# Attention, expert layer and gated MLP on one Trainium2 core: router and gate work moved between VectorE, ScalarE and GpSimd, gates applied by TensorE, first expert weights loaded without a wait

## Chip, cores and metric

The kernel is one program on 1 core of a Trainium2 chip. The metric is the device time of one execution in microseconds (us), lower is better. The engines are called PE (TensorE), DVE (VectorE), ACT (ScalarE), POOL (GpSimd) and SP (SyncE, which only issues DMAs here).

## The reference

Three stages follow one another on 1536 tokens (2 batches of 768) with 512 features.

```
out = decayed linear attention(q, k, v, lam)          # B=2, H=8, S=768, head 64, blocks of 64
x   = out.transpose(0, 2, 1, 3).reshape(1536, 512)
logits = x @ w_gate + modality_bias[modality_id]      # 8 experts
e_idx  = argmax(logits);  gate_w = softmax(logits)[e_idx]
x[mask_e] = gate_w * (relu(x[mask_e] @ w1[e]) @ w2[e])   # F = 1024
h = x @ w_in                                          # F = 2048
y = (h * clip(h + 3, 0, 6) / 6) @ w_out
```

## The kernel before

**Attention.** 16 steps (`NH`), n = 0 to 15: batch, pair of heads, half of the sequence; a step has three chunks of 128 positions. Steps 0 to 7 are batch 0. On PE, iteration t of one loop runs `scores(t)` (L957), `state_products(t)` (L968), then `outputs(t-1)` (L984 and L988), `logits(t-2)` (L1002) and `token_transposes(t-2)` (L1048). Odd t and even t differ a little, since the first chunk of a sequence has no state behind it. ACT scales the keys (`kd`, L450), copies the outputs (`xT`, L458) and the token rows (L464) out of PSUM and issues their store to `x_scratch` (L470). DVE masks the scores (`am`, L656) and carries the states (`st`, L671, L673). POOL scales the queries (`qsT`, L377). Each engine runs its program in order, and semaphores link them.

**Loads.** SP issues all loads of q, k, v (`qk_in` L274, `kv_in` L280; four buffers each, so load n waits until step n-4 has used its buffer), of the decay masks (`mask`, L284, built from `powers` in SBUF), of the constants (`cst`, 128 x 856 f32, L298), the gate weights, modality ids (L305) and biases (L306). Loads 4 and later stand behind all of these in SP's program. The powers of the decay are made by POOL in a chain of seven doublings (L367), the mask of the first pair by DVE (L627).

**Router of batch 0, beside the attention of batch 1.** DVE runs `token_biases` (L634 to L646) after step 5's states. It begins with three casts of constants to bf16 (L636 to L638). `logit_rows` follows at t = 9, `expert_choice` at 10, `positions` at 11, `lanes` and `expert_slots` at 12, `first_slots` and `token_ids` at 13, `gates` at 14, `sorted_gates` after 15. PE sums prefixes and sorts ids (`sort_ids`, L1032, t = 13) and gates (`sort_gates`, L1040, t = 15) with small bf16 products. POOL gathers the sorted rows of a tile of 128 tokens with an indirect DMA (L403) once the ids are known.

**Hand-over.** Four gathered tiles must be ready before the first expert product. Each is scaled by its gate (DVE L834; ACT L481 for tiles 4 and later), transposed by PE in four pieces (`sorted_transposes`, L1080, in transpose mode), and split into `x_hi` (ACT, L485) and `x_lo` (DVE, L839) for products in three fp32r passes. SP loads expert weights in pairs (`w_raw`, 512 KB each for the up part, L321, and the down part, L325). ACT copies them to `w_hi` (L498), DVE forms `w_lo` (L821). In `load_slot(0, ...)` SP stops between the up part and the down part of the first pair until the first four gathers have landed (`first_rows`, L328 to L331).

**Slots.** An expert slot is 400 token columns times one expert's weights: 8 `first_product` (L1086 to L1088) and 8 `second_product` (L1118 to L1120) on PE. Slot 0 also carries the router of batch 1 on DVE and the transposes of tiles 4 and 5, slot 1 those of tiles 6 to 11. The other slots run in a loop, then the MLP runs in three groups of 512 tokens, which ends the kernel.

Of the kernel before, what the change touches and what calls it, by code (L numbers as in the profile page):

```python
# [16 lines left out]
C_ID, C_TRI, C_ONE = 0, P, 2 * P  # L17
C_REV = 3 * P
C_KTHR = C_REV + 8
C_TRI8 = C_KTHR + 64  # L20
C_LANE = C_TRI8 + 64
C_TILE = C_LANE + P
C_COUNT = C_TILE + 16
C_TOK = C_COUNT + 16
C_SIDX = C_TOK + 32


def shape_constants(B, S, H, E, F_slot):

    T = B * S  # L30
    k_max = -(-S // F_slot)
    n_slots = B * (k_max + E - 1)
    c = np.zeros((P, C_SIDX + n_slots * E), np.float32)
    c[:, C_ID:C_ID + P] = np.eye(P)
    c[:, C_TRI:C_TRI + P] = np.triu(np.ones((P, P)), 1)
    c[:, C_ONE:C_ONE + P] = 1.0
    c[:, C_REV:C_REV + E] = E - np.arange(E)
    c[:, C_KTHR:C_KTHR + E * k_max] = np.tile(F_slot * np.arange(k_max), E)
    c[:, C_TRI8:C_TRI8 + E * E] = np.tril(np.ones((E, E))).reshape(-1)
    c[:, C_LANE:C_LANE + P] = np.arange(P) - P  # L40
# [4 lines left out]
    c[:, C_SIDX:] = np.repeat(np.arange(n_slots), E)  # L45
    return c


def build(nc, qk, kv, lam, mod_id, w_gate, mod_bias, w1, w2, w_in, w_out, cst_in, out):
# [26 lines left out]
    with ctx:  # L76
# [9 lines left out]
        tri_b = sb("tri_b", [P, P], BF16)  # L86
        one_b = sb("one_b", [P, P], BF16)
        lane_b = sb("lane_b", [P, P], BF16)
        wg = sb("wg", [P, KC, 32])
        lgT = sb("lgT", [NCH * 32, 4, P])  # L90
# [12 lines left out]
        g_part = sb("g_part", [P, 3, NTB], BF16)  # L103
        g_rest = sb("g_rest", [P, NTB])
        gate_s = sb("gate_s", [P, NTB])
# [15 lines left out]
        ge_k = sb("ge_k", [1, E, KMAX])  # L121
        slots_e = sb("slots_e", [1, E])
        n_before = sb("n_before", [1, E, E])
# [3 lines left out]
        off_e = sb("off_e", [1, E])  # L127
# [56 lines left out]
        s_pw = sem("s_pw")  # L184
        s_dbl = sem("s_dbl")
# [27 lines left out]
        s_til = sem("s_til")  # L213
        s_idp = sem("s_idp")
        s_hot = sem("s_hot")
        s_sid = sem("s_sid")
        s_xd4 = sem("s_xd4")
        s_xg = sem("s_xg")
# [49 lines left out]
        def _(sp):  # L268
# [39 lines left out]
            for n in range(4, NH):  # L308
                load_qk(n)
                load_kv(n)  # L310

            def load_weights(pairs_before, p, up, down, between=None):

                r = p % 4

# [919 lines left out]
```

## Time and profile before

| what | us |
|---|---|
| runs of before | 508.87, 507.89, 503.56; median 507.89 |
| profiled execution, whole | 503.31 |
| its span, from first to last instruction | 501.5 |
| PE busy in the span | 477.8 |
| first expert product starts at | 84.39 |
| DVE, ACT, POOL busy in the span | 260.1, 204.0, 52.3 |

All times of the rows below count from the span's start. "[3.66 <-ACT kd L450]" at a row's end means that the engine sat idle 3.66 us before it and that ACT's instruction of line 450 released it. "x12" merges twelve records of one line; an fp32 product leaves two records. A PE record's duration includes the flow through the array, so the distance between the starts of two rows tells what a product costs.

### The profile page before, as it was taken

How to read it: one execution, taken by the hardware profiler on the slowest of the kernel's cores; microseconds unless marked ns; L12 is line 12 of the kernel's file. 1: busy time of each engine (PE TensorE's matmuls, PEld its weight loads, DVE VectorE, ACT ScalarE, POOL GpSimd, SP SyncE). 2: the span in 40 equal slices, each digit the busy share in tenths (PEclk: the TensorE clock that was granted, in tenths of full speed). 3: DMA queues.
4: the chain of work that ended last, by engine and by line, in shares of the span. 5: the costliest groups of instructions: out<-in, count | busy, mean ns of one | idle time of the engine just before them, and what ended most of it. 6: DMA issues, size and time to landing. Idle time of an engine off the chain costs nothing.

```text
span 501.5 us, 7881 instructions
## 1 busy us (share of the span) xinstructions
PE 477.8 (95%) x2930; PEld 410.1 (82%) x2933; DVE 260.1 (52%) x456; ACT 204.0 (41%) x319; POOL 52.3 (10%) x65
## 2 busy tenths in 40 slices
PE   5979977999899999999999999999999999999995
PEld 2667865999899999998888888888888888888883
DVE  7475896668654444535543345455433545543331
ACT  2253526433563434425433344444334435433331
POOL 5262250005000000000000000300000030000003
PEclk9898999999999999999999999999999999999999
DMA  6995959736524233342233222423322242220002
GB/s 171 254 364 177 287 160 300 260 111 184 169 85 160 93 126 126 106 145 84 90 124 120 87 84 85 167 85 112 128 96 86 84 167 86 96 72 0 2 0 84
DMA packets 48339, 65.41 MB, mean 130 GB/s; under 512 B 4784, under 2 KB 32304, under 8 KB 48304
## 3 DMA queue, kind: packets, MB, share of 16 engines
q1 hardware_dynamic: 39840, 55.11, 33.3%
q0 software_dynamic: 1920, 6.29, 3.7%
q10 hardware_dynamic: 6544, 3.54, 2.3%
q8 instruction: 22, 0.36, 0.3%
q14 instruction: 13, 0.11, 0.1%
HBM read 58.25 MB, written 6.29 MB: 129 GB/s over the span
## 4 chain that ended last, share of the span: by engine, by line
PE 85%; DVE 7%; SPq 2%; issue 2%; DMA 1%; POOL 1%; ACT 1%; ACTq 0%; DVEq 0%
PE ps L1086 13%; PE ps L1118 13%; PE ps L1120 13%; PE ps L1088 13%; PE ps L1087 13%; PE ps L1119 13%; PE ps L988 1%; PE ps L984 1%; PE ps L957 1%; PE ps L1080 1%; DVE am L656 1%; DMA kv_in<-in_kv 1%; DVE st L673 1%; DVE tri_b L636 1%; PE ps L1048 1%
## 5 line engine op out<-in xcount | busy, mean ns | idle before, releaser
L821 DVE TENSOR_TENSOR w_lo<-w_raw,w_hi 128x1024 fp32r<-128x1024 f32 x80 | 94.6, 1222 | 64.1 <-ACT w_hi L498 64.0
L1086 PE MATMUL ps<-x_hi,w_hi 128*128 128x512 f32 (+2 forms) x320 | 120.3, 376 | 2.5 <-DVE h_lo L860 1.5
L1088 PE MATMUL ps<-x_hi,w_lo 128*128 128x512 f32 (+2 forms) x320 | 119.2, 372 | 0.0
L1087 PE MATMUL ps<-x_lo,w_hi 128*128 128x512 f32 (+2 forms) x320 | 118.8, 371 | 0.0
L498 ACT ACTIVATE w_hi<-w_raw 128x1024 fp32r<-128x1024 f32 x80 | 80.5, 1052 | 52.1 <-PE ps L1120 51.3
L912 DVE SCALAR_TENSOR_TENSOR stage<-stage,ps 128x512 f32<-128x512 f32 x48 | 33.0, 687 | 100.9 <-ACT stage L578 100.1
L578 ACT ACTIVATE stage<-ps,half 128x512 f32<-128x512 f32 x48 | 33.0, 688 | 117.3 <-PE ps L1088 117.3
L1118 PE MATMUL ps<-w_hi,h_hi 128*128 128x512 f32 x192 | 75.9, 395 | 0.0
L1120 PE MATMUL ps<-w_hi,h_lo 128*128 128x512 f32 x192 | 75.5, 393 | 0.0
L1119 PE MATMUL ps<-w_lo,h_hi 128*128 128x512 f32 x192 | 74.8, 389 | 0.0
L1086 PEld LDWEIGHTS ps<-x_hi,w_hi 128*128 128x128 f32 x320 | 60.0, 188 | 11.1 <-issue 1.7
L1088 PEld LDWEIGHTS ps<-x_hi,w_lo 128*128 128x128 f32 x320 | 60.0, 188 | 8.3
L1087 PEld LDWEIGHTS ps<-x_lo,w_hi 128*128 128x128 f32 x320 | 60.1, 188 | 8.1
L428 POOL DMA_INDIRECT out<-rows,out_ids x12 | 12.8, 1066 | 362.9 <-ACT rows L567 277.4
L1118 PE MATMUL ps<-h_hi,w_hi 128*128 128x400 f32 x128 | 43.8, 343 | 0.0
L1120 PE MATMUL ps<-h_hi,w_lo 128*128 128x400 f32 x128 | 43.8, 342 | 0.0
L1119 PE MATMUL ps<-h_lo,w_hi 128*128 128x400 f32 x128 | 43.7, 342 | 0.0
L1120 PEld LDWEIGHTS ps<-w_hi,h_lo 128*128 128x128 f32 x192 | 36.0, 188 | 8.7
L1119 PEld LDWEIGHTS ps<-w_lo,h_hi 128*128 128x128 f32 x192 | 36.1, 188 | 8.3
L1118 PEld LDWEIGHTS ps<-w_hi,h_hi 128*128 128x128 f32 x192 | 36.0, 188 | 7.6
L537 ACT ACTIVATE h_hi<-ps 128x400 fp32r<-128x400 f32 x32 | 16.1, 502 | 45.6 <-PE ps L1088 45.1
L905 DVE TENSOR_TENSOR h_lo<-stage,h_hi 128x512 fp32r<-128x512 f32 x48 | 32.9, 685 | 0.3
(149 smaller groups left out, 466.7 us busy)
## 6 DMA issues: line engine op xcount, KB each, us to landing
w_raw<-in_moe_w SPq DMA_DIRECT2D x32, 512.0 KB, 4.3
w_raw<-in_moe_w_in SPq DMA_DIRECT2D x24, 512.0 KB, 3.4
w_raw<-in_moe_w_out SPq DMA_DIRECT2D x24, 512.0 KB, 4.7
qk_in<-in_qk SPq DMA_DIRECT2D x16, 384.0 KB, 5.1
kv_in<-in_kv SPq DMA_DIRECT2D x15, 384.0 KB, 5.3
x_scratch<-stage ACTq DMA_DIRECT2D x16, 192.0 KB, 5.0
cst<-in_cst SPq DMA_DIRECT2D x1, 428.0 KB, 5.1
kv_in<-in_kv ACTq DMA_DIRECT2D x1, 384.0 KB, 4.0
```

The source lines that it names most:

```text
L498: act.activation(w_hi[p % 2][:, part, :], w_raw[p % 4][:, part, :], ACTF.Copy).then_inc(s_whi, 1)
L537: act.activation(h_hi[:, j % 4, 0:SLOT], ps[:, HB + j % 2, 0:SLOT], ACTF.Relu)\
L578: act.activation(relu6[:, j % 2, :], ps[:, HB + j % 4, :], ACTF.Relu, bias=half6[:, :], scale=SCALE6).then_inc(s_r6, 1)
L821: dve.tensor_tensor(w_lo[p % 2][:, part, :], w_raw[p % 4][:, part, :], w_hi[p % 2][:, part, :].bitcast(F32), ALU.subtract).then_inc(s_wlo, 1)
L905: dve.tensor_tensor(h_lo[:, j % 4, :], gated[:, j % 2, :], h_hi[:, j % 4, :].bitcast(F32), ALU.subtract).then_inc(s_hlo, 1)
L912: dve.scalar_tensor_tensor(gated[:, j % 2, :], relu6[:, j % 2, :], 1.0, ps[:, HB + j % 4, :], ALU.min, ALU.mult).then_inc(s_gt, 1)
L1086: pe.matmul(bank_out, sh_, mh_, start=(z == 0), stop=False)
L1087: pe.matmul(bank_out, sh_, ml_, start=False, stop=False)
L1088: ins = pe.matmul(bank_out, sl_, mh_, start=False, stop=(z == len(pairs) - 1))
L1118: pe.matmul(o, a, mv, start=(j == 0), stop=False)
L1119: pe.matmul(o, a, mvl, start=False, stop=False)
L1120: ins = pe.matmul(o, al, mv, start=False, stop=(j == n_j - 1))
```

## The change

It has these parts.

1. **Constants.** The bf16 constants come from the host as `half` (128 x 384, 16 bit), the constants of one partition as `row`; `cst` shrinks from 856 to 200 columns. The three casts on DVE go, and `token_biases` runs at t = 3.
2. **Powers.** ACT makes them, pair by pair (`pair_powers`): pairs 0 and 1 before its first keys, pairs 2 and 3 at t = 1. SP loads q, k, v of step 2 ahead of the masks, and the masks of pairs 2 and 3 only after all powers.
3. **Router.** `gates` is cut to three operations on DVE and runs at t = 12; the split of the gates in bf16 parts goes to POOL (`sorted_gate_parts`). `expert_slots` is shorter and runs at t = 13 after `token_ids`; the columns of slots go to slot 0. PE sorts gates at t = 14.
4. **Gates applied by PE.** DVE makes diagonal matrices of the gates (`diag`, 128 x 768). `sorted_transposes` is now an fp32 product of the gathered rows with the diagonal. The scaling on DVE (4 tiles) and ACT (8 tiles) goes. The first four tiles run inside the attention loop at t = 16 and 17.
5. **First weights.** `first_rows` goes: SP issues the first pairs of expert weights with no wait for the gathers.

```diff
@@ SP
             load_kv(1)
-            sp.wait_ge(s_pw, 9)
+            load_qk(2)
+            load_kv(2)
+            sp.wait_ge(s_pz, 2)
+            sp.wait_ge(s_pw, 15)
             load_mask(2)
             load_mask(3)
-            load_qk(2)
-            load_kv(2)
-            load_mask(4)
-            load_mask(5)
             sp.dma_start(cst[:, :], cst_in).then_inc(s_cst, 16)
...
             load_kv(3)
-            load_mask(6)
-            load_mask(7)
+            sp.wait_ge(s_pw, 29)
+            for h in range(4, H):
+                load_mask(h)
+            sp.dma_start(half[:, :], half_in).then_inc(s_cst, 16)
+            sp.dma_start(row[:, :], row_in).then_inc(s_cst, 16)
             sp.dma_start(mod_raw[:, :, :], mod_id.rearrange("(t p) w -> p t w", p=P)).then_inc(s_mod, 16)
...
-                if between is not None:
-                    between()
...
-            def first_rows():
-
-                for r in range(4):
-                    sp.wait_ge(s_srt[r], 16)
...
+            sp.wait_ge(s_first, 1)
+            load_slot(0, first_e)
+            load_slot(1, first_e)
@@ POOL
+            def sorted_gate_parts(b):
+                shape = [P, NTB, NTB]
+                pool.wait_ge(s_gate, b + 1)
+                pool.tensor_tensor(gate_rest[:, 0, :, :], in_tile[:, :, :],
+                                   gate[:, :].unsqueeze(2).to_broadcast(shape), ALU.mult).then_inc(s_gp, 1)
...
@@ ACT
+            def pair_powers(group):
+                for b in range(7):
+                    n = 1 << b
+                    for i in range(2):
+                        pair = 2 * group + i
+                        act.wait_ge(s_pw, 14 * group + 2 * b + i if b else 1)
+                        act.activation(powers[:, pair, P + n:P + 2 * n], powers[:, pair, P:P + n], ACTF.Copy,
+                                       scale=powers[:, pair, P + n - 1:P + n]).then_inc(s_pw, 1)
...
-                if t == NH:
+                if t == NH - 1:
                     w_hi_part(0, 0, 0, 0)
-
-            for t in range(4):
-                sorted_hi(t)
-            weigh(4)
+                if t >= NH:
+                    sorted_hi(2 * (t - NH))
+                    sorted_hi(2 * (t - NH) + 1)
@@ DVE
-                dve.tensor_copy(tri_b[:, :], cst[:, C_TRI:C_TRI + P])
-                dve.tensor_copy(one_b[:, :], cst[:, C_ONE:C_ONE + P])
-                dve.tensor_copy(lane_b[:, :], cst[:, C_LANE:C_LANE + P])
...
+            def gate_diagonals(b):
+                wide = [P, NTB, P]
                 dve.wait_ge(s_sid, 2 * b + 2)
-                dve.tensor_copy(gate_s[:, :], ps[:, BR, R_GATE:R_GATE + NTB]).then_inc(s_ids, 1)
...
+                dve.tensor_tensor(diag[:, :, :], ident.unsqueeze(1).to_broadcast(wide),
+                                  ps[:, BR, R_GATE:R_GATE + NTB].unsqueeze(2).to_broadcast(wide), ALU.mult)\
+                   .then_inc(s_diag, 1)
...
-                if t == 5:
+                if t == 3:
                     token_biases()
@@ PE
+            def sorted_transposes(t):
+                pe.wait_ge(s_diag, t // NTB + 1)
+                pe.wait_ge(s_srt[t % 4], 16 * (t // 4 + 1))
+                if t >= 2:
+                    pe.wait_ge(s_xl, t - 1)
+                for c in range(KC):
+                    ins = pe.matmul(ps[:, TB + t % 2, c * P:(c + 1) * P], rows[:, t % NTB, c * P:(c + 1) * P],
+                                    diag[:, t % NTB, :], start=True, stop=True)
+                ins.then_inc(s_st_t, 1)
...
-                if t == 15:
+                if t == 14:
                     sort_gates(0)
...
+                if t >= NH:
+                    sorted_transposes(2 * (t - NH))
+                    sorted_transposes(2 * (t - NH) + 1)
...
-            for t in range(4):
-                sorted_transposes(t)
-                keep_warm(2, BO)
+            keep_warm(3, BO)
```

On SP, the loads at the start, before (`qk_in`, `kv_in` are q, k, v of a step, `mod_raw` the modality ids):

```order
L280 DMA kv_in<-in_kv 128x768
L284 DMA mask<-powers 128x1x128 x2
L274 DMA qk_in<-in_qk 128x768
L280 DMA kv_in<-in_kv 128x768
L284 DMA mask<-powers 128x1x128 x2
L298 DMA cst<-in_cst 128x856
L300 DMA wg<-in_moe_w_gate 128x4x8
L274 DMA qk_in<-in_qk 128x768
L280 DMA kv_in<-in_kv 128x768
L284 DMA mask<-powers 128x1x128 x2
L305 DMA mod_raw<-in_moe_modality_id 128x12x2
L306 DMA biases<-in_moe_modality_bias 128x16
```

and the same place on SP after the change:

```order
L281 DMA qk_in<-in_qk 128x768
L287 DMA kv_in<-in_kv 128x768
L291 DMA mask<-powers 128x1x128 x2
L304 DMA cst<-in_cst 128x200
L306 DMA wg<-in_moe_w_gate 128x4x8
L281 DMA qk_in<-in_qk 128x768
L287 DMA kv_in<-in_kv 128x768
L291 DMA mask<-powers 128x1x128 x4
L312 DMA half<-in_half 128x384
L313 DMA row<-in_row 1x208
L314 DMA mod_raw<-in_moe_modality_id 128x12x2
L315 DMA biases<-in_moe_modality_bias 128x16
```

The loads of step 2 moved ahead of every mask; the masks of pairs 2 and 3 (four of the eight heads) moved behind those of step 3; the loads of step 4, which follow L306 before and L315 now, still stand behind the modality ids and biases.

On DVE, steps 13 to 15, before (`ids` are the sorted tokens, `ex` the exponentials of the logits, `g_part` and `gate_parts` the split gates):

```order
L722 CAST ids<-ps 128x6
L723 TENSOR_SCALAR out_ids<-ps 128x6
L656 TENSOR_TENSOR am<-ps,mask 128x3x128 x2
L671 COPY st<-ps 128x128
L673 SCALAR_TENSOR_TENSOR st<-st,powers,ps 128x128 x2
L727 TENSOR_REDUCE mx<-ex 128x6
L728 TENSOR_SCALAR mx<-mx 128x6
L729 RECIPROCAL gate<-mx 128x6
L730 CAST g_part<-gate 128x6
L731 TENSOR_TENSOR g_rest<-gate,g_part 128x6
L732 CAST g_part<-g_rest 128x6
L733 TENSOR_TENSOR g_part<-g_rest,g_part 128x6
```

and on DVE after the change, steps 12 and 13:

```order
L734 TENSOR_TENSOR in_lane<-half,lane 128x384 x2
L746 TENSOR_REDUCE mx<-ex 128x6
L747 TENSOR_SCALAR mx<-mx 128x6
L748 RECIPROCAL gate<-mx 128x6
L672 TENSOR_TENSOR am<-ps,mask 128x3x128 x2
L691 SCALAR_TENSOR_TENSOR st<-st,powers,ps 128x128 x2
L741 TENSOR_SCALAR out_ids<-ps 128x6
L742 CAST ids<-ps 128x6
L762 TENSOR_SCALAR some_e<-n_e 1x8
```

The gates moved ahead of step 13's scores, the split of them left DVE, and the ids moved ahead of the table of slots.

On PE, from the last logits of the attention to the first expert product, before (`cst` holds the identity, `rows` the gathered rows, `zeros` is the operand of products that only keep PE busy):

```order
L1002 MATMUL ps<-xT,wg 32x128 x3
L1048 MATMUL ps<-cst,xT 128x128 x3
L1080 MATMUL ps<-cst,rows 128x128 x4
L943 MATMUL ps<-zeros 128x512 x2
L1080 MATMUL ps<-cst,rows 128x128 x4
L943 MATMUL ps<-zeros 128x512 x2
L1080 MATMUL ps<-cst,rows 128x128 x4
L943 MATMUL ps<-zeros 128x512 x2
L1080 MATMUL ps<-cst,rows 128x128 x4
L943 MATMUL ps<-zeros 128x512 x2
L1086 MATMUL ps<-x_hi,w_hi 128x400
```

and after the change:

```order
L1010 MATMUL ps<-xT,wg 32x128 x3
L1057 MATMUL ps<-cst,xT 128x128 x3
L1066 MATMUL ps<-diag,rows 128x128 x8
L1010 MATMUL ps<-xT,wg 32x128 x3
L1057 MATMUL ps<-cst,xT 128x128 x3
L1066 MATMUL ps<-diag,rows 128x128 x8
L951 MATMUL ps<-zeros 128x512 x3
L1096 MATMUL ps<-x_hi,w_hi 128x400
```

Two of the four tiles moved ahead of the last logits, transposes became products with `diag`, and the products with zeros stand in one group of three.

## Rows read from the trace of the kernel before

**Rows 1.** The page, part 1: TensorE (PE), busy us (share of the span), instructions.
```profile
PE 477.8 (95%) x2930; PEld 410.1 (82%) x2933; DVE 260.1 (52%) x456; ACT 204.0 (41%) x319; POOL 52.3 (10%) x65
```

**Rows 2.** Windows: us, busy time of each engine, PEclk, DMA share, GB/s.
```profile
12.00:14.00 2.00, 2.00 (x13) 1.50 (x15) 1.33 (x4) 0.02 (x1) 0.00 (x0) 0.50 0.86 295
...
40.00:42.00 2.00, 2.00 (x23) 1.55 (x20) 0.50 (x2) 0.21 (x1) 0.10 (x1) 0.50 0.00 1
```

**Rows 3.** Timeline, 10 to 25 us: start, duration, instruction, [idle before <- releaser].
```profile
11.38 0.57 PE L968 MATMUL ps<-kv_in,kd 128*64 128x64 f32 x12 [3.66 <-ACT kd L450]
...
17.21 2.62 SPq L306 DMA_DIRECT2D biases<-in_moe_modality_bias  x1
...
23.67 0.99 POOL L377 TENSOR_TENSOR qsT<-qk_in,powers 128x384 f32<-128x384 f32 x1 [3.00 <-DMA qk_in<-in_qk]
...
24.58 0.80 ACT L450 ACTIVATE kd<-kv_in,mask 128x192 f32<-128x192 f32 x2 [2.59 <-DMA kv_in<-in_kv]
```

**Rows 4.** Timeline, attention steps 6 to 10: the scores (L957) and VectorE's first cast.
```profile
30.93 3.65 DVE L636 CAST tri_b<-cst 128x128 bf16<-128x128 f32 x1
...
31.36 0.94 PE L957 MATMUL ps<-qk_in 64*128 64x128 f32 x12
...
37.57 0.94 PE L957 MATMUL ps<-qk_in 64*128 64x128 f32 x12 [2.63 <-DVE am L656]
...
42.85 0.94 PE L957 MATMUL ps<-qk_in 64*128 64x128 f32 x12
...
46.36 0.94 PE L957 MATMUL ps<-qk_in 64*128 64x128 f32 x12
...
49.53 0.94 PE L957 MATMUL ps<-qk_in 64*128 64x128 f32 x12
```

**Rows 5.** Timeline, step 13 to the outputs of step 15.
```profile
60.36 0.94 PE L957 MATMUL ps<-qk_in 64*128 64x128 f32 x12
...
63.43 0.44 PE L1032 MATMUL ps<-id_parts,in_lane 128*128 128x6 bf16 x12
...
72.58 0.61 PE L1040 MATMUL ps<-gate_parts,in_lane 128*128 128x6 bf16 x18 [0.92 <-DVE gate_parts L735]
...
74.35 0.44 PE L984 MATMUL ps<-qsT,st 128*64 128x128 f32 x4 [1.17 <-DVE st L673]
```

**Rows 6.** Timeline, from the last outputs to the first expert product.
```profile
75.81 0.42 PE L1002 MATMUL ps<-xT,wg 128*32 128x128 f32 x6
...
76.16 0.55 PE L1048 MATMUL ps<-cst,xT 128*128 128x128 f32 x3
...
83.01 0.60 ACT L485 ACTIVATE x_hi<-ps 128x512 fp32r<-128x512 f32 x1 [0.39 <-PE ps L1080]
...
83.64 0.69 DVE L839 TENSOR_TENSOR x_lo<-ps,x_hi 128x512 fp32r<-128x512 f32 x1 [0.30 <-ACT x_hi L485]
...
84.39 0.45 PE L1086 MATMUL ps<-x_hi,w_hi 128*128 128x400 f32 x1 [0.98 <-DVE x_lo L839]
```

**Rows 7.** Timeline: fp32 products of step 14; one gathered tile's transposes among expert products.
```profile
66.15 0.42 PE L984 MATMUL ps<-qsT,st 128*64 128x128 f32 x4
...
66.37 0.42 PE L988 MATMUL ps<-am,kv_in 128*64 128x128 f32 x4
...
86.68 0.60 PE L1080 MATMUL ps<-cst,rows 128*128 128x128 f32 x4
...
87.30 0.34 PE L1087 MATMUL ps<-x_lo,w_hi 128*128 128x400 f32 x1
...
87.48 0.34 PE L1088 MATMUL ps<-x_hi,w_lo 128*128 128x400 f32 x1
```

**Rows 8.** Timeline: the first gather, the second half of the first weight pair.
```profile
68.00 1.14 POOL L403 DMA_INDIRECT rows<-x_scratch,ids  x1 [4.07 <-DVE ids L722]
...
77.73 0.38 SPq L325 DMA_DIRECT2D w_raw<-in_moe_w  x1
```

**Rows 9.** Timeline: TensorE's wait in slot 1.
```profile
128.24 0.42 PE L1086 MATMUL ps<-x_hi,w_hi 128*128 x1 [1.49 <-DVE h_lo L860]
```

More of the change, by code:

```diff
@@ L44, in shape_constants, with build @@
     c[:, C_TOK + T // P:C_TOK + 2 * (T // P)] = np.arange(P)[:, None]
-    c[:, C_SIDX:] = np.repeat(np.arange(n_slots), E)
-    return c
-def build(nc, qk, kv, lam, mod_id, w_gate, mod_bias, w1, w2, w_in, w_out, cst_in, out):
+    half = np.zeros((P, 3 * P), np.float32)
+    half[:, H_TRI:H_TRI + P] = np.triu(np.ones((P, P)), 1)
+    half[:, H_ONE:H_ONE + P] = 1.0
+    half[:, H_LANE:H_LANE + P] = np.arange(P) - P
+    half = (half.view(np.uint32) >> 16).astype(np.uint16).view(np.int16)
+    row = np.concatenate([np.tril(np.ones((E, E))).reshape(-1), np.repeat(np.arange(n_slots), E)])
+    return {"cst": c, "half": half, "row": row.astype(np.float32).reshape(1, -1)}
+def build(nc, qk, kv, lam, mod_id, w_gate, mod_bias, w1, w2, w_in, w_out, cst_in, half_in, row_in, out):
     B, NPAIR, _, _, _, _ = qk.shape
@@ L310, in _, with load_weights @@
                 load_kv(n)
-            def load_weights(pairs_before, p, up, down, between=None):
+            def load_weights(pairs_before, p, up, down):
                 r = p % 4
@@ L420, in _ @@
             stored_rows(1)
-            for t in range(NTB, NT):
+            gather(NTB)
+            gather(NTB + 1)
+            sorted_gate_parts(1)
+            for t in range(NTB + 2, NT):
                 gather(t)
@@ L547, in slot @@
                         sorted_hi(NTB + j - 1)
-            for s in range(KMAX):
-                slot(s, s)
-                results_hi(s, tab0[0:1, KMAX + s:KMAX + s + 1])
-            act.wait_ge(s_tab, 2)
+            slot(0, 0)
+            results_hi(0)
+            slot(1, 1)
+            act.wait_ge(s_col, 1)
+            results_hi(1, second_col[0:1, 0:1])
+            act.wait_ge(s_tab, 1)
             n_slot = act.value_load(tab[0:1, 3 * NALL:3 * NALL + 1], min_val=B * KMAX, max_val=NALL)
@@ L737, in gates @@
[L737 to L745 removed]
+                dve.reciprocal(gate[:, :], mx[:, :]).then_inc(s_gate, 1)
@@ L753, in expert_slots @@
-                dve.tensor_reduce(s_incl_e[:, b, :], s_before[:, :, :], axis=AXX, op=ALU.add)
-                link(dve.tensor_reduce(off_e[:, :], n_before[:, :, :], axis=AXX, op=ALU.add))
+                link(dve.tensor_scalar(some_e[:, :], n_e[:, :], 0.0, None, ALU.is_gt))
+                for k in range(1, KMAX):
+                    link(dve.scalar_tensor_tensor(some_e[:, :], n_e[:, :], float(k * SLOT), some_e[:, :],
+                                                  ALU.is_gt, ALU.add))
+                link(dve.tensor_tensor(s_before[:, :, :], some_e[:, :].unsqueeze(1).to_broadcast(ee), tri8, ALU.mult))
@@ L755, in expert_slots, with expert_columns @@
+                link(dve.tensor_reduce(s_incl_e[:, b, :], s_before[:, :, :], axis=AXX, op=ALU.add))
+            def expert_columns(b):
                 if b:
```

268 lines of the change are left out of this document (119 added, 149 removed).

## The prediction

> **What bounds the kernel now.** I read the page first. TensorE is busy 477.8 us, 95% of the span [rows 1], so the end moves only if TensorE gets less work, waits less, or runs less at half clock. I then read the timeline stage by stage and looked for places where TensorE stands still or its clock falls. The expert and MLP products start at 84.39 [rows 6]. Behind that point I found one wait above 1 us, 1.49 us in slot 1 [rows 9]. So the change must be worth what it brings forward this start, less what it adds to TensorE behind it. Ahead of 84.39 four places matter.
>
> At the start TensorE waits 3.66 us for the first scaled keys [rows 3], and from 12 to 14 us it runs at half of its speed, the 1.2 GHz level [rows 2].
>
> At step 7 the scores start 2.63 us late, because VectorE has been casting constants since 30.93 [rows 4]. From 40 to 42 the clock is halved again [rows 2].
>
> At the end of the attention TensorE waits 0.92 us for the gate parts and 1.17 us for a state, while VectorE does the gates [rows 5].
>
> From the last outputs (74.35) to the first expert product (84.39) pass 10.04 us [rows 5, 6].
>
> **An undisturbed step.** Step 8 to 9 takes 46.36 - 42.85 = 3.51, step 9 to 10 49.53 - 46.36 = 3.17 [rows 4]. I use 3.51 from an even step to the next odd one, and 3.17 from an odd one.
>
> **Part 1, the casts.** The scores of step 6 start at 31.36, of step 7 at 37.57, of step 8 at 42.85 [rows 4]. That is 6.21 and 5.28 instead of 3.51 and 3.17, a loss of 2.70 + 2.11 = 4.81. The second number is mostly the half clock that followed the wait. The casts go, and what is left of the token biases moves to step 3. It needs the modality loads, which land shortly ahead of the loads of step 4, so it should be done before step 4's scores need masking. Gain 4.8. It would be less if the loads of keys and values became the limit once this pause is gone: a rival below.
>
> **Part 2, powers and masks.** VectorE's chain for the first mask no longer shares its time with GpSimd's powers, and the loads of step 2 come earlier. TensorE's first state products, at 11.38 after 3.66 us of waiting [rows 3], could start up to 2 us earlier, and steps 1 to 3 could gain another 1 us. But look at what stands at step 4. GpSimd gets step 4's queries at 23.67 and ScalarE its keys at 24.58, both released by a DMA [rows 3]. These loads are issued behind the biases, whose issue alone holds SP 2.62 us from 17.21 [rows 3]. In the new order SP waits for ScalarE's second set of powers before four masks, two small loads, the ids and the biases. I estimate those powers at about 13.5 (14 small activations after the keys of step 1), so the biases come at 17 to 18, much as before. Then everything gained ahead of step 4 is given back at step 4. I take 0; the bounds are -1 (SP is later by the two extra loads) and +3 (SP's long issue was only a backlog, which a shorter `cst` and the earlier loads remove; the waits of ScalarE and of GpSimd in front of these two rows, 2.59 and 3.00, are what there is to win).
>
> The price of being early is a longer pause of TensorE before step 4, about 3 us. Both half-clock stretches of before follow a pause of 2.6 to 3.7 us [rows 2 to 4], and the one at step 7 cost about 1.6 of its 2.11. I count a third such stretch at two in three: -1.0, between 0 and -1.6.
>
> **Part 3, the router.** From the scores of step 13 (60.36) to the outputs of step 15 (74.35) pass 13.99 us [rows 5]. Undisturbed this is 3.17 + 3.51 + 3.17 = 9.85, plus the sorting of ids (0.44) and of gates (0.61) [rows 5], 10.90. The new order puts three short gate operations ahead of step 13's scores where nine of the slot table stood, and takes the split of the gates off VectorE. The split is on GpSimd, whose results are needed only at the end of step 14, more than 3 us after they can be ready. So I expect almost the whole difference: +3.1, at least +1.5.
>
> **Part 4, the hand-over.** Outputs and logits take 76.16 - 74.35 = 1.81, the three token transposes 0.55 [rows 5, 6]. Then come two tiles. A product with the diagonal is a true fp32 product of 128 columns. The only such products in the trace run in pairs on two halves of the array: a pair costs 66.37 - 66.15 = 0.22, while the whole 128 x 128 array is used by none. I take 0.22 for one product, 0.88 for a tile. Two tiles end at 2.36 + 1.76 = 4.1 after the outputs began. The last logits and transposes (76.16 - 75.81 = 0.35, and 0.55) bring it to 5.0, tile 2 to 5.9, tile 3 to 6.8. Then 0.60 for `x_hi` and 0.69 for `x_lo` and the hops between them (83.01 to 84.39 is 1.38) [rows 6] give 8.2 instead of 10.04: +1.8. Gathers and first weights must be there. Before, the first gather was issued 68.00 - 60.36 = 7.6 after step 13's scores, and the first four had landed by 77.73, 9.7 later [rows 5, 8]. With the ids ahead of the slot table I estimate the first issue at 5.5, so tile 3 is there at 15.2; its product comes at 10.9 + 5.9 = 16.8. The slack is 1.6.
>
> The skill has a rule that bears on this product. The Trainium skill, "FP8 and Floating Point Precision", section "TensorE Precision Notes", says that a true fp32 product takes four passes through the array. Four passes of 128 columns at 2.4 GHz are 0.21 us by that page, an estimate; the pair of half-array products agrees with its 0.22 [rows 7].
>
> **Part 4 in the slots.** Here TensorE never waits, so its work counts in full. Between expert products one tile of transposes shifts the following one by 87.30 - 86.68 less one product of 87.48 - 87.30: 0.62 - 0.18 = 0.44 [rows 7]. The new tile costs 0.88, so each adds 0.44. Eight tiles lie in slots 0 and 1. One of them stands directly ahead of the wait of 1.49 [rows 9] and only fills it. 7 x 0.44 = 3.1 is lost. Bounds for a product: 0.15, if two halves are no faster than one whole (0.22 / 2 = 0.11, no loss at all), to 0.36, if its two weight loads (0.19 each is the nearest row's record [rows 7], about 0.07 apart) hide behind nothing: 1.44 a tile, 8 x 1.0 = 8 lost. The wait of 1.49 stays: VectorE's table of all slots still stands ahead of the results it holds up.
>
> **Part 5, no wait for the gathered rows.** The down half of the first pair was issued at 77.73, when the gathers had landed [rows 8]. ScalarE took it up only after 83.6, so it was not late, and the missing wait gives nothing of its own. It lets 2 MB of weights run beside the gathers. I take 0 here, down to -3.
>
> **Sum.** 4.8 + 0 - 1.0 + 3.1 + 1.8 - 3.1 + 0 = 5.6 us. The profiled execution took 503.31 (span 501.5, 1.8 around it), which gives 497.7. But the runs of before lie at 503.56, 507.89 and 508.87, and the profiled one is at the lower end. I place before at 505.6, halfway between 503.3 and the median 507.9, and get **500.0**.
>
> **Rivals.**
>
> *A, the start is kept.* The loads of step 4 come early enough. For it: 328 KB less of `cst` and a queue that was busy early. Against: SP's new wait for the second powers. Then +2.5 at step 4, no third half-clock stretch (+1.0), and up to 0.4 of the wait for keys: 5.6 + 3.9 = 9.5, time 496.1.
>
> *B, the weights slow the gathers.* The first gather is issued at 68.00, together with one load of 512 KB [rows 8]; now four stand ahead of it. TensorE reaches the tiles in order and stands at the first late one, with the last logits behind it. 3 us late beyond the slack cost 2.5: gain 3.1, time 502.5.
>
> *C, slower than before: the product with the diagonal hides nothing.* Twelve tiles have 48 such products. Each 0.36 instead of 0.22: 8 lost in the slots instead of 3.1, and 16 x 0.14 = 2.2 in the hand-over. 5.6 - 4.9 - 2.2 = -1.5, time 507.1. It decides from 0.22 + 5.6/48 = 0.34 per product. For it: no row shows a fp32 product with a full array. Against: half-array products run at the rate of four passes with their loads hidden.
>
> *D, the pause returns.* From step 4 on the loads of keys land just ahead of their use, and the pause at step 7 let them catch up. If each of steps 6 to 9 waits 0.6, 2.4 of the 4.8 are gone: time 502.4.
>
> **Chances.** The forecast 0.50, A 0.14, B 0.14, C 0.10, D 0.12. About 1% is what a measurement of this kernel can tell from no change; against before at 505.6 that is a gain of 5.1. Of the forecast's chance I give 0.33 to above it, since the sum is only just beyond; A adds 0.14, and since the median shown is the higher one, B and D add 0.08. Faster 0.55, same 0.37, slower 0.08 (most of C, with a run more above). The range goes from A less half the spread of runs, 493, to C and one more, 508.
>
> **What would show it.** In the new profile: step 4's keys still released by a DMA at 23 to 25.5; no wait in steps 6 and 7, and step 8 starting near 39; the outputs of step 15 near 67; the first expert product at 75.5 to 76.5; a diagonal product every 0.22 us, a tile adding 0.9 in slot 1; the wait in slot 1 at 1 to 1.7. I am wrong if step 4 starts at 22 (A), if the tiles of the hand-over wait for `rows` (B), if a tile takes 1.4 (C), or if the keys of steps 5 to 9 wait for DMAs with TensorE behind them (D).

## The result

| | median us (range, runs) | ratio to before, 95% interval |
|---|---|---|
| before | 505.35 (502.99 to 508.87, 15) | |
| after | 502.24 (500.40 to 503.35, 14) | 0.9933 [0.9909, 0.9957] |

The change gains 3.1 us by the medians and 3.4 us by the ratio, 0.6 to 0.7%; the interval allows 2.2 to 4.6 us. One more execution of after took 686.26 us at a mean granted clock of 0.66, where the other 14 have 0.99, and is left out. The profiled execution of after took 501.79 (span 500.0), that of before 503.31 (span 501.5). So the two profiles account for 1.5 us, because the profiled run of before was among its fastest.

The page of after, part 1, beside [rows 1]:

```profile
PE 481.9 (96%) x2973; PEld 416.1 (83%) x2976; DVE 249.4 (50%) x430; ACT 205.9 (41%) x340; POOL 51.4 (10%) x67
```

PE has 4.1 us more to do, DVE 10.7 less (most of DVE's are the three casts, whose records sum to 7.5 us and overlap, see below). The longest waits of PE in after (total, times, longest, us):

```profile
PE ps L1010 <- DMA row<-in_row: 3.9, 1, 3.9
PE ps L976 <- ACT kd L466: 2.9, 1, 2.9
...
PE ps L1096 <- DVE h_lo L863: 1.1, 1, 1.1
```

The wait for `am` of [rows 4] is gone. A new one heads the list: the first logits (L1010) wait for `row`. In the timeline of after it stands between steps 2 and 3, and the masks stand ahead of it on SP:

```profile
13.92 3.55 SPq L291 DMA_DIRECT2D mask<-powers  x4
17.52 1.27 SPq L312 DMA_DIRECT2D half<-in_half  x1
18.83 0.34 SPq L313 DMA_DIRECT2D row<-in_row  x1
...
22.47 0.65 PE L1010 MATMUL ps<-xT,wg 128*32 128x128 f32 x6 [3.88 <-DMA row<-in_row]
```

The counter `s_cst` stood for one load before and stands for three now (`cst`, `half`, `row`), and PE's wait went from 16 to 48 with it, though the first logits read none of the two new ones. The windows of after (columns as in [rows 2]) show what the DMA engines and PE do meanwhile:

```profile
18.00:20.00 2.00, 0.59 (x12) 0.34 (x8) 0.80 (x3) 0.49 (x1) 0.99 (x1) 1.00 0.71 68
20.00:22.00 2.00, 0.00 (x0) 0.00 (x0) 0.00 (x0) 0.00 (x0) 0.00 (x0) 0.83 0.74 65
22.00:24.00 2.00, 1.53 (x11) 0.85 (x11) 0.00 (x0) 0.01 (x1) 0.00 (x0) 0.50 0.68 67
24.00:26.00 2.00, 2.00 (x22) 1.77 (x24) 0.36 (x1) 0.48 (x1) 0.00 (x0) 0.50 0.97 370
```

While the masks move, the DMA engines are busy at 0.7 of their time and carry 65 to 68 GB/s; the loads of q, k, v behind them run at 370. PE stands still from 18.6 to 22.47 and then works at half clock (1.2 GHz) until 28.

The remaining places. Steps 5 to 9 run undisturbed; these are the scores of steps 5 and 8:

```profile
32.55 0.94 PE L965 MATMUL ps<-qk_in 64*128 64x128 f32 x12
...
42.40 0.94 PE L965 MATMUL ps<-qk_in 64*128 64x128 f32 x12
```

Step 13's scores, step 15's outputs, the tiles of the hand-over (two each in the rows of 16), the first expert product and the first tile among expert products, in the timeline of after:

```profile
59.91 0.94 PE L965 MATMUL ps<-qk_in 64*128 64x128 f32 x12
...
70.47 0.44 PE L992 MATMUL ps<-qsT,st 128*64 128x128 f32 x4
...
72.66 1.95 PE L1066 MATMUL ps<-diag,rows 128*128 128x128 f32 x16
...
76.10 2.02 PE L1066 MATMUL ps<-diag,rows 128*128 128x128 f32 x16 [0.66 <-DVE x_lo L847]
...
79.53 0.45 PE L1096 MATMUL ps<-x_hi,w_hi 128*128 128x400 f32 x1 [0.77 <-DVE x_lo L847]
...
81.82 1.05 PE L1066 MATMUL ps<-diag,rows 128*128 128x128 f32 x8
...
82.90 0.34 PE L1097 MATMUL ps<-x_lo,w_hi 128*128 128x400 f32 x1
```

The account of the two profiled executions, each number a difference between starts of rows ahead of the prediction and of those above (the start of before's step 5, 28.19, is from the same timeline):

| stretch | before | after | gain | forecast |
|---|---|---|---|---|
| start to step 5 | 28.19 | 32.55 | -4.36 | 0 - 1.0 |
| step 5 to step 8 | 14.66 | 9.85 | 4.81 | 4.8 |
| step 8 to step 13 | 17.51 | 17.51 | 0 | 0 |
| step 13 to the outputs of step 15 | 13.99 | 10.56 | 3.43 | 3.1 |
| outputs to first expert product | 10.04 | 9.06 | 0.98 | 1.8 |
| behind it | 417.11 | 420.47 | -3.36 | -3.1 |
| sum | 501.5 | 500.0 | 1.50 | 5.6 |

The first line is the least certain, since it compares one execution with one. The runs below that share after's start reach step 5 at 31.32 to 32.27 (e3, e4, c4), and c1, which shares the start of before up to step 4, reaches it at 30.76 where before has 28.19.

### The profile page after: what moved, and what is told of

The parts are those of the page before. It is cut to its first block, busy times and chain, and to the rows that moved or that the text cites. A ratio compares the mean times of both kernels' runs of the same rounds, so it can differ in the third digit from the quotient of the medians.

```text
span 500.0 us, 7947 instructions
## 1 busy us (share of the span) xinstructions
PE 481.9 (96%) x2973; PEld 416.1 (83%) x2976; DVE 249.4 (50%) x430; ACT 205.9 (41%) x340; POOL 51.4 (10%) x67
## 4 chain that ended last, share of the span: by engine, by line
PE 91%; DVE 3%; DMA 1%; ACT 1%; SPq 1%; issue 1%; POOL 0%; ACTq 0%; DVEq 0%
PE ps L1096 13%; PE ps L1128 13%; PE ps L1130 13%; PE ps L1098 13%; PE ps L1097 13%; PE ps L1129 13%; PE ps L965 2%; PE ps L1066 2%; PE ps L996 2%; PE ps L992 2%; PE ps L1057 2%; PE ps L976 1%; PE ps L1010 1%; DMA row<-in_row 1%; SPq L291 1%; DMA lam_c<-in_lam 1%
```

## Experiments

Each was compared with the kernel before on the same chip, so the ratios can be set side by side and the medians of different chips less well. Step starts are those of the scores on PE, in the profiled execution.

| label | median us (runs) | ratio [95%] | steps 3, 5, 8 start | first expert product |
|---|---|---|---|---|
| before | 504.12 to 504.84 on the four chips | | 20.27, 28.19, 42.85 | 84.39 |
| after | | | 23.88, 32.55, 42.40 | 79.53 |
| e1_cst_alone | 500.91 (8) | 0.9925 [0.9895, 0.9956] | 19.33, 32.18, 42.03 | 79.21 |
| e2_loads_ahead | 501.05 (12) | 0.9914 [0.9886, 0.9942] | 19.25, 28.06, 41.67 | 78.85 |
| e5_masks_act_queue | 499.25 (6) | 0.9883 [0.9850, 0.9917] | 18.84, 25.52, 40.30 | 77.24 |
| e6_warm_pause | 503.29 (12) | 0.9958 [0.9929, 0.9988] | 23.69, 32.67, 44.54 | 81.44 |
| e3_gates_act | 498.20 (6) | 0.9873 [0.9835, 0.9911] | 23.36, 31.85, 41.71 | 79.30 |
| e4_rows_waited | 501.94 (12) | 0.9947 [0.9925, 0.9970] | 23.79, 32.27, 42.12 | 79.56 |
| e7_best | 495.02 (6) | 0.9800 [0.9766, 0.9834] | 19.29, 25.96, 40.15 | 77.03 |
| b1_casts_gone | 505.36 (12) | 1.0009 [0.9978, 1.0041] | 20.18, 29.20, 43.34 | 85.01 |
| c1_padding_moved | 500.61 (9) | 0.9925 [0.9899, 0.9950] | 20.87, 30.76, 40.61 | 82.24 |
| c2_casts_gone_padding_moved | 500.03 (6) | 0.9916 [0.9886, 0.9947] | 20.02, 28.79, 38.64 | 80.17 |
| c3_best_padding_moved | 491.07 (6) | 0.9732 [0.9703, 0.9760] | 18.98, 25.66, 36.09 | 72.94 |
| c4_after_biases_at_5 | 505.43 (12) | 1.0017 [0.9995, 1.0039] | 23.48, 31.32, 44.07 | 81.27 |

### The start: who holds the loads of step 4

**e1**, the changed kernel, PE and POOL wait for `cst` alone:

```diff
-            sp.dma_start(half[:, :], half_in).then_inc(s_cst, 16)
+            sp.dma_start(half[:, :], half_in).then_inc(s_hlf, 16)
...
-                    pe.wait_ge(s_cst, 48)
+                    pe.wait_ge(s_cst, 16)
```

> The changed kernel, but the first logits wait for the constants in cst alone (as before), and half and row have a semaphore of their own. Theory W (the 3.88 us that TensorE waited for row cost the start-up its gain): logits of step 0 run at about 18.7 instead of 22.47, step 3's scores start near 19.5 instead of 23.88; step 4 then waits for its own loads, which were issued at 21.44 in the changed kernel and land near 25 to 26, so step 5 starts near 29.8 instead of 32.55 and the kernel ends 2.5 to 3.5 us earlier, 499. Rival Q (only the queue counts: the loads of step 4 set the pace whatever the logits wait for): step 5 starts at 32 as in the changed kernel, 0 to 0.5 us faster, 502.

Step 3 started at 19.33 instead of 23.88, and then step 4 stood still instead. The timeline of e1:

```profile
26.32 0.94 PE L967 MATMUL ps<-qk_in 64*128 64x128 f32 x12 [3.75 <-DMA qk_in<-in_qk]
```

Of the 3.9 us that the wait had taken, 0.4 were won by step 5 (32.18 against 32.55), and the ratio is that of after within its interval. So the new wait costs next to nothing beyond what stands behind it: the loads of step 4 were issued at 21.25, behind the same masks, and `qk_in` of step 4 released PE at 26.32, where before starts step 4 at 23.83. What is gained ahead of step 4 is given back there, as the prediction argued, but 2.5 us are lost on top, and with the half clock that follows this pause (0.50 from 28 to 30) and 0.87 us of waiting for its keys the step lasts 5.86 us instead of 3.51.

**e2**, e1 with the loads of step 4 between the masks, and the biases at t = 5:

```diff
+            load_mask(4)
+            load_mask(5)
+            load_qk(4)
+            load_kv(4)
+            load_mask(6)
+            load_mask(7)
...
-                if t == 3:
+                if t == 5:
                     token_biases()
```

> As the one above, and SP also issues the loads of step 4 between the masks of pair 2 and of pair 3, ahead of half, row, modality ids and biases; the token biases are made after step 5 again. If what is left at step 4 is the place of its loads in SP's queue: step 4 starts near 22.8, step 5 near 26.2, no second stretch of half clock, 6 to 6.5 us faster than the changed kernel, 496. If the loads are late because all 16 DMA engines are busy, step 5 starts at 29 or later and it is no faster than the kernel above, 499.

The wait moved on to step 5 (2.06 us for `qk_in`, then 1.16 for `kd`), and step 8 started 0.36 us before e1's. Putting one step's loads ahead handed the lateness to the next: the loads of step 5 were issued at 24.01, behind two masks, `half`, `row`, the ids and the biases.

**e5** is e1 with the masks of pairs 2 and 3 taken off SP (ACT issues two at step 1 and two at step 2), the loads of step 4 right behind those of step 3, and the biases at t = 5.

```diff
+            def act_mask(h):
+                row = powers[(h % 2) * DH:(h % 2) * DH + 1, h // 2, 0:P]
+                act.dma_start(mask[:, h, :], bass.AP(row.tensor, row.offset, [row.ap[0], [1, P], [1, P]]))\
+                    .then_inc(s_msk[h // 2], 16)
```

> As the first experiment (first logits wait for cst alone), but the masks of pairs 2 and 3 are issued from ScalarE's queue, and SP issues the loads of step 4 right behind those of step 3; token biases after step 5. Theory M (the masks' packets, read from one partition, move 27 to 50 GB/s where loads move 350, and whatever stands behind them in the same queue is late): step 4 starts near 22.5, step 5 near 26.2, step 8 near 36.5 instead of 42.4, 5 to 6 us faster than the changed kernel, 496.5. Rival E (the packets hold the 16 DMA engines, whatever queue they come from): the loads of steps 4 to 6 are as late as with the loads ahead, step 8 at 41 or later, 0 to 1 us faster than the first experiment, 500.5.

Step 5 started at 25.52, 7 us before after's, with no half clock on the way. The same four masks were copied, but the loads of step 5 went out at 18.45 instead of e2's 24.01. So copying the masks does not by itself make the loads late; what stands ahead of the loads on SP does, as far as step 5. But only 2.1 us of it was left at step 8. The timeline of e5:

```profile
28.88 3.63 DVE L667 CAST mod_f<-mod_bit 128x12 f32<-128x12 int32 x1
...
34.96 0.94 PE L976 MATMUL ps<-qk_in 64*128 64x128 f32 x12 [2.03 <-DVE am L683]
```

The wait of [rows 4], which the change was credited with removing, is back, in a kernel without the casts.

**e6**, the changed kernel with 14 products of zeros ahead of the first logits, so that the clock stays up:

```diff
                 if n == 0:
+                    keep_warm(14)
                     pe.wait_ge(s_sml, 16)
```

> The changed kernel with 14 products with zeros on TensorE ahead of the first logits, that is in the pause of 3.88 us. If the half clock after the pause is what carries the loss past step 4: no half clock from 21 to 28, step 4's state products follow its keys (26.5), step 5 starts near 30 instead of 32.55, 2 to 2.5 us faster, 499.8. If the late loads alone set the pace, the clock does not matter, step 5 stays at 32 or later, 0 to 0.5 us, 502.

The clock stayed at 1.00 through the pause and step 4 started at 26.86 instead of 29.04. Step 5 then waited 2.24 us for `am`, the clock was halved near 33.85, and step 8 came 2.1 us later than after's. The same wait again, two steps earlier.

### Step 7: casts or a collision

**b1**, the kernel before without its three casts; the constants come as `half` by one more load (96 KB), which SP issues behind the biases and ahead of step 4's loads:

```diff
-                dve.tensor_copy(tri_b[:, :], cst[:, C_TRI:C_TRI + P])
-                dve.tensor_copy(one_b[:, :], cst[:, C_ONE:C_ONE + P])
-                dve.tensor_copy(lane_b[:, :], cst[:, C_LANE:C_LANE + P])
+                dve.wait_ge(s_hlf, 16)
```

> The kernel before, with only the three casts gone: the bf16 constants are loaded by one DMA more behind the biases. By my term of 4.8 us (2.70 of waiting and 2.11 mostly of half clock) step 7 starts near 34.9 and step 8 near 38.1 instead of 42.85, 4 to 5 us faster than before, 500.3. Rival D (the loads of keys were about to limit, the pause let them catch up): step 8 at 40 or later, 1 to 3 us, 503.

Nothing was gained: 1.0009. Steps 5 to 8 took 14.14 us against 14.66, and step 5 came 1.0 us later, with one load more ahead of step 4's. DVE's timeline of b1 shows what took the casts' place:

```profile
31.94 3.60 DVE L640 TENSOR_SCALAR mod_bit<-mod_raw 128x12 int32<-128x12 int32 x1
35.58 0.92 DVE L641 CAST mod_f<-mod_bit 128x12 f32<-128x12 int32 x1
36.53 0.17 DVE L642 TENSOR_SCALAR mod_n<-mod_f 128x12 f32<-128x12 f32 x1
```

and POOL's timeline of b1 what ran beside it:

```profile
31.78 1.00 POOL L380 TENSOR_TENSOR qsT<-qk_in,powers 128x384 f32<-128x384 f32 x1 [2.18 <-PE ps L989]
32.71 1.43 POOL L387 MEMSET x_hi<- 128x1600 f32 x1
34.08 1.43 POOL L388 MEMSET x_lo<- 128x1600 f32 x1
35.48 0.99 POOL L380 TENSOR_TENSOR qsT<-qk_in,powers 128x384 f32<-128x384 f32 x1
```

An operation on 12 numbers per partition took 3.60 us. It ended 0.03 us behind POOL's second fill (35.51), and the next one, 0.92 us, lay under POOL's next instruction. The third ran free and took 0.17. These fills are `padding`, which POOL runs at n = 4 and 6 and which nobody needs before the slots. So a theory for three more runs: an operation of this kind on DVE is held while POOL's run, and the casts had only been first in line.

**c1**, the kernel before, casts and all, with the fills at n = 8 and 10:

```diff
-                if n in (4, 6):
-                    padding(n // 2 - 2)
+                if n in (8, 10):
+                    padding(n // 2 - 4)
```

> The kernel before, with one edit: GpSimd's two pairs of fills (padding) run with steps 8 and 10 instead of 4 and 6. The three casts on VectorE stay. Theory C (collision): the 6.5 us that VectorE spent in the first two casts were waiting for the two fills of GpSimd, 1.43 us each, that ran beside them; with the fills elsewhere the casts take under 0.5 us each, step 7 starts near 33.5 to 34.5 with a wait on am under 0.8 us instead of 2.63, the half clock of steps 7 and 8 is gone, and step 8 starts 4 to 5.5 us earlier than 42.85: the time falls by 4 to 5 us against the kernel before, ratio 0.990 to 0.992. Rival K (casts): the casts are slow in themselves; step 7 starts near 37.6 as before, and the time stays within 0.5 us of before.

DVE's timeline of c1, against the 3.65 us of [rows 4]:

```profile
33.50 0.91 DVE L636 CAST tri_b<-cst 128x128 bf16<-128x128 f32 x1
34.34 0.21 DVE L637 CAST one_b<-cst 128x128 bf16<-128x128 f32 x1
34.48 0.21 DVE L638 CAST lane_b<-cst 128x128 bf16<-128x128 f32 x1
34.61 0.16 DVE L639 TENSOR_SCALAR mod_bit<-mod_raw 128x12 int32<-128x12 int32 x1
```

The first cast lay under POOL's scaling of queries (33.34 to 34.34), the others under nothing. Steps 5 to 8 took 9.85 us, PE did not wait for `am` at step 7, and the time fell to 500.61: as much as the whole change gains, from one moved call. Steps 7 and 8 did not start when expected (37.44 and 40.61), since step 5 itself came 2.6 us late in this execution: the half-clock stretch of the start lay near 27 to 30 instead of 12 to 15.

**c2**, c1 without the casts.

> The kernel before without its casts and with the fills of GpSimd at steps 8 and 10. Theory C: the same as the kernel with the fills moved alone, less at most 0.7 us for three short casts, so 4 to 5.5 us faster than before; the small operations of the token biases take 0.17 to 0.26 us each. Rival K (the casts and the fills each cost something by themselves): at least 2 us faster than the kernel with the fills moved alone.

500.03 against 500.61, the intervals overlap: three casts that took 0.91, 0.21 and 0.21 us cost little, as the collision theory has it, and the first bias operation took 0.86 in the first cast's place.

**c4**, the changed kernel with the biases back at t = 5:

```diff
-                if t == 3:
+                if t == 5:
                     token_biases()
```

> The changed kernel with one edit: the token biases run behind step 5 again, as in the kernel before, instead of behind step 3. Theory C (collision): VectorE reaches them at 35.3, GpSimd starts its second pair of fills at 36.06; the first operations of 0.17 to 0.26 us slip ahead, and at least one of those that read one SBUF operand is held until the fills end near 38.9, unless all of them are through by 36.3: VectorE's next scores product slips up to 2 us, of which PE has 1.5 us of cover, so the time is 0 to 2.5 us above the changed kernel's. Rival K (the move of the biases is worth nothing): all the operations take 0.17 to 0.26 us, and the time is that of the changed kernel within 0.3 us.

505.43, ratio 1.0017 instead of 0.9933: all that the change gains is gone. DVE's timeline of c4

```profile
34.47 3.19 DVE L655 TENSOR_SCALAR mod_bit<-mod_raw 128x12 int32<-128x12 int32 x1
37.69 0.93 DVE L656 CAST mod_f<-mod_bit 128x12 f32<-128x12 int32 x1
```

beside POOL's

```profile
34.83 1.43 POOL L379 MEMSET x_hi<- 128x1600 f32 x1
36.20 1.43 POOL L380 MEMSET x_lo<- 128x1600 f32 x1
```

Steps 5 to 8 took 12.75 instead of 9.85, 2.9 us more. The median is 3.2 us above after's, which comes from another comparison; by the ratios it is 4.2. That is above the 0 to 2.5 expected: two operations were held and not one, and POOL's fills had come at 34.83 and not at 36.06. In the profiled execution of c4 step 5 came 1.2 us earlier than in after, so that the first expert product is only 1.7 us later; where the rest of the difference arises is open. PE waited 2.26 us for `am` at step 7; its clock stayed at 1.00. In the changed kernel itself the same operations ran from 27.33 to 28.7, each in 0.17 to 0.26, and POOL's instructions began at 28.43. They missed each other by a narrow margin, because POOL's turn at step 4 came late. In e6, with the biases at t = 3 as in after, POOL's turn came 2.2 us earlier, and they met. DVE's timeline of e6, and POOL's:

```profile
26.42 3.59 DVE L655 TENSOR_SCALAR mod_bit<-mod_raw 128x12 int32<-128x12 int32 x1
```

```profile
27.19 1.43 POOL L379 MEMSET x_hi<- 128x1600 f32 x1
28.56 1.43 POOL L380 MEMSET x_lo<- 128x1600 f32 x1
```

The operation ended at 30.01, the second fill at 29.99.

### The slots, the rows, and the sum of what was learned

**e3**, the changed kernel with tiles 4 to 11 scaled by ACT and transposed as before:

```diff
-                pe.wait_ge(s_diag, t // NTB + 1)
-                pe.wait_ge(s_srt[t % 4], 16 * (t // 4 + 1))
+                if t < 4:
+                    pe.wait_ge(s_diag, 1)
+                    pe.wait_ge(s_srt[t % 4], 16 * (t // 4 + 1))
+                else:
+                    pe.wait_ge(s_xg, t - 3)
```

> The changed kernel, but tiles 4 to 11 are scaled by ScalarE and transposed as before; only the first four tiles use the product with the diagonal. If the product costs twice the transposes where TensorE never waits: 8 tiles x 0.46, less one that lies ahead of the wait in slot 1, so 3 to 3.5 us faster than the changed kernel, 499. If the loss behind the first expert product has another cause (VectorE's diagonals, GpSimd's parts), 0 to 1 us, 501.5.

The first expert product came at 79.30, the span ended at 495.7: 4.1 us were gained behind it. In the timeline of e3 a tile is back at 82.21 - 81.59 - 0.18 = 0.44:

```profile
81.59 0.60 PE L1089 MATMUL ps<-cst,rows 128*128 128x128 f32 x4
...
82.21 0.35 PE L1120 MATMUL ps<-x_lo,w_hi 128*128 128x400 f32 x1
```

Eight tiles at 0.90 - 0.44 are 3.7 us of these 4.1. Applying gates on PE costs in the slots about what was forecast, and ACT does it there at no cost to PE.

**e4**, the changed kernel with `first_rows` restored between the up and the down part of the first pair.

```diff
-            load_slot(0, first_e)
+            load_slot(0, first_e, first_rows)
```

> The changed kernel, but SP again stops between the up and the down half of the first pair until four gathers have landed. My theory: the missing wait is worth nothing, 0 within 0.5 us, the first expert product at 79.5 within 0.5. Rival: the weights in flight beside the first load delay it (ScalarE waited 1.30 us for it), then it comes up to 1 us earlier with the wait; or the loads without a wait are what made the hand-over short, then it is 1 us or more slower.

501.94 and 79.56: part 5 is worth nothing, as forecast.

**e7** joins e5 and e3, and has ACT and DVE split the first expert weights behind tiles 0 and 1:

```diff
-                if t == NH - 1:
-                    w_hi_part(0, 0, 0, 0)
                 if t >= NH:
                     sorted_hi(2 * (t - NH))
                     sorted_hi(2 * (t - NH) + 1)
+                if t == NH:
+                    w_hi_part(0, 0, 0, 0)
```

> The masks from ScalarE's queue, the gates of tiles 4 to 11 by ScalarE with transposes, and ScalarE's and VectorE's first weight part put behind the split of tiles 0 and 1 in the hand-over. If the gains add up: 5.5 + 4 + 0.7, 492 to 493.5. If the start-up gives nothing (rival E), 497.5.

495.02, but its first bias operation took 3.41 us at 29.12 and PE waited 2.24 us for `am` at step 7. **c3** is e7 with the fills at n = 8 and 10.

> The fastest kernel so far (masks 4 to 7 on ScalarE's queue, step 4's loads ahead, ScalarE weighing eight tiles, the first expert weights behind the sorted tiles; 495.02 us) with the fills of GpSimd at steps 8 and 10. Theory C: the bias operation that took 3.41 us falls to 0.17, step 7 starts near 32.9 instead of 35.19 with its wait gone, the half clock of 35.79 to 39.20 is gone too, the first expert product comes at 72 to 73.5 instead of 77.03, and the time is 490 to 491.5 us, ratio to before near 0.972. Rival M (loads): the transfers of steps 7 and 8, with DMA near its full share from 20 to 36, arrive too late to be used earlier; half of the gain goes into waits for qk_in and kv_in, and the time is 492.5 to 494.

491.07. The first bias operation took 0.99 us, under POOL's scaling of queries alone; steps 5 to 8 took 10.43 instead of 14.19, and the first expert product moved from 77.03 to 72.94. The loads held little back (rival M is out): PE waits for `qk_in` once, 0.9 us at the very start, and 0.25 us at step 5 for keys whose load had come late. c3 is 13.4 us, 2.7%, below before, four times what the change gained.

## Why the prediction was right or wrong

The time, 500.0, was 2.2 us too low, inside the range, and the place of before (505.6) was where its median lies (505.35). The gain was 3.1 to 3.4 us instead of 5.6. That is less than the 5.1 from which the prediction counts a change as faster (0.55) and not as the same (0.37). The signs that it named for times of day failed together: step 8 at 42.40 and not near 39, the outputs of step 15 at 70.47 and not near 67, the first expert product at 79.53 and not at 75.5 to 76.5. Nearly all of this comes from the start (part 2).

**Part 1** (4.8) has the size it was given and the wrong cause. The step that failed is "The casts go": b1 takes them away and gains nothing, c1 keeps them and gains all of it. The 3.65 us in [rows 4] were time in which DVE was held by POOL's two fills. What removed the wait was the other half of the edit, the move of the biases to t = 3, which the prediction mentions only for the order of loads (c4). That this half kept them clear of the fills was luck: nothing in the prediction or in the edit provides for it, and in e6 they met at t = 3 as well.

I read a duration in the timeline as work. Two clues stood in the trace: a cast of 128 numbers per partition took 3.65 and the third, equal one 1.01; and POOL's timeline had the fills from 31.70 to 34.50, the time of the slow casts. DVE's timeline of before, behind the cast of [rows 4]:

```profile
31.77 2.88 DVE L637 CAST one_b<-cst 128x128 bf16<-128x128 f32 x1
34.57 1.01 DVE L638 CAST lane_b<-cst 128x128 bf16<-128x128 f32 x1
```

and POOL's:

```profile
31.70 1.43 POOL L384 MEMSET x_hi<- 128x1600 f32 x1
33.07 1.43 POOL L385 MEMSET x_lo<- 128x1600 f32 x1
34.46 1.03 POOL L377 TENSOR_TENSOR qsT<-qk_in,powers 128x384 f32<-128x384 f32 x1
```

The first two casts end at 34.58 and 34.65, just behind the second fill. Their records overlap, so the sum of their durations is not time spent. The Trainium skill has the rule, in "SBUF — State Buffer", section "Who interferes with whom": VectorE and GpSimd share a pair of ports under an exclusive lock, and copies, casts and scalar operations that use both ports can be blocked by a GpSimd instruction for its whole length. The traces agree: 3.19 to 3.65 us with fills beside them against 0.16 to 0.21 for the same kinds of instruction without.

**Part 2** (0, and -1.0 for the clock) is the failed term of the sum: -4.36. The step that failed is "the biases come at 17 to 18, much as before". SP's rows in before, behind the biases of [rows 3]:

```profile
19.94 0.42 SPq L274 DMA_DIRECT2D qk_in<-in_qk  x1
```

and in after, with ACT's first keys of step 4:

```profile
20.20 1.15 SPq L315 DMA_DIRECT2D biases<-in_moe_modality_bias  x1
21.44 0.38 SPq L281 DMA_DIRECT2D qk_in<-in_qk  x1
...
26.45 0.80 ACT L466 ACTIVATE kd<-kv_in,mask 128x192 f32<-128x192 f32 x2 [1.98 <-DMA kv_in<-in_kv]
```

The powers were there as estimated (first mask issued at 13.92, estimate 13.5), but four masks, `half`, `row` and the ids held SP for 3.55 + 1.27 + 0.34 + 0.95 us, and the loads of step 4 went out 1.5 us later than in before. ACT's keys were released 1.9 us later than in before (24.58), so the transfer took 0.4 us longer too. The lower bound of -1 had room for the two small loads alone. e1 shows that this loss stands whatever the logits wait for: step 5 at 32.18 instead of 28.19.

In after the same loss shows at another place, and the prediction did not have that either: the first logits wait for `row`, 3.88 us. The half-clock stretch behind that pause cost more than 1.0: steps 2 and 3 took 8.04 + 5.16, undisturbed they take 3.51 + 3.17, and without the wait 2.64 us are left. With PE kept busy through the pause (e6) step 3 took 3.17 instead of 5.16, so 2.0 of these are the clock. Against this stand 0.92 us gained by step 2 and 1.24 that before lost in steps 2 to 4 (3.51 + 3.56 + 4.36 instead of 3.51 + 3.17 + 3.51).

**Part 3** (3.1) gave 3.43, as forecast. No run takes it alone, but after and the nine other profiles with the change's router have 10.56 or 10.57 from step 13 to the outputs of step 15, and c1, with the old router, has 13.99 as before. **Part 4, hand-over** (1.8) gave 0.98. The chain was right up to the first tiles (2.19 us after the outputs, 2.36 forecast). Tiles 2 and 3 then started 5.63 us after the outputs instead of 5.0, because they waited 0.66 us for `x_lo` of tile 0: the tiles share two PSUM buffers, which the prediction did not count. And four tiles took 1.88 + 2.07 from start to start of what follows, instead of 3.52. ACT's chain was longer too, since it splits the first weights ahead of the last outputs and waits for them:

```profile
72.37 1.06 ACT L508 ACTIVATE w_hi<-w_raw 128x1024 fp32r<-128x1024 f32 x1 [1.30 <-DMA w_raw<-in_moe_w]
```

That row of after's timeline holds the copy of the last outputs back to 73.33. In e7, where the split stands behind tiles 0 and 1, the stretch is 77.03 - 68.22 = 8.81, so about 0.25 of the 0.86 (9.06 instead of 8.2) came from there.

**Part 4, slots** (-3.1) was -3.36: a tile costs 82.90 - 81.82 - 0.18 = 0.90, so 0.225 per product where 0.22 was taken. (The 0.19 of a weight load, in its bounds, does not stand in [rows 7]; the page of before has 188 ns for it.) The four passes of the Trainium skill's "FP8 and Floating Point Precision" ("TensorE Precision Notes") agree with it, also for a product that uses the whole array. **Part 5** (0) was 0 (e4).

**The rivals.** A is out: step 4's keys in after are released by a DMA at 26.45, later than the forecast's 23 to 25.5. B is out: the tiles of the hand-over wait for `x_lo`, not for `rows`. C is out at 0.225. D did not show in after, whose steps 5 to 9 have no wait, but it is what e2 ran into at step 5.

## What to carry to other kernels

When a small VectorE operation takes microseconds, look at GpSimd's row at the same time before calling it work, and put fills that nobody needs soon where VectorE has only operations that read PSUM. A cause is shown by removing it and little else: here an edit that removed the named cause gained nothing, and one that kept it gained as much as the whole change. When loads are added to a semaphore that others count, every waiter waits for all of them, and when a wait is removed at the start of a loop, ask which load ends the next one.

## What the runs showed that I had not expected

A VectorE operation of 12 elements per partition was held 3.19 us through one scaling and two fills of GpSimd that followed one another without a gap (c4, 33.89 to 37.63); it did not get in between them. It did end at 37.66, ahead of the scaling that POOL's row has from 37.60, which then held the next one. Operations that read PSUM kept their length beside fills. DVE's timeline of c1:

```profile
48.27 1.02 DVE L656 TENSOR_TENSOR am<-ps,mask 128x384 f32<-128x384 f32 x2 [0.85 <-PE ps L957]
49.21 0.28 DVE L671 COPY st<-ps 128x128 f32<-128x128 f32 x1
49.53 0.73 DVE L673 SCALAR_TENSOR_TENSOR st<-st,powers,ps 128x128 f32<-128x128 f32 x2
```

beside POOL's fills

```profile
47.63 1.43 POOL L384 MEMSET x_hi<- 128x1600 f32 x1
49.00 1.43 POOL L385 MEMSET x_lo<- 128x1600 f32 x1
```

They take 1.02, 0.28 and 0.73 there as they do with POOL idle.

Copying a decay mask from one partition into 128 (64 KB) fills 0.7 of the DMA engines' time at 48 to 68 GB/s, where the loads of q, k, v carry 332 to 370 in after's windows from 24 to 32. With the masks on ACT's queue and the loads of step 4 right behind those of step 3, step 5 came 7 us sooner (e5); the two were not tried apart. And a half-clock stretch does not always come at the same place: before and c1 start with the same loads, before has the clock at 0.50 from 12 to 14 and c1 from 28 to 30, and they reach step 5 at 28.19 and 30.76.
